# Six 512-token blocks per layer in place of eight 384-token ones, with scans for the decays and the attention stages spread over the steps

## The diff under test

- **Blocks.** A block is 512 tokens, four units: 6 blocks a layer, 192 steps, and each product matmul has 512 columns.
- **Decays.** `decay` replaces product, product_end and inverse: for each pair of heads one scan over 128 tokens gives `prod`, one scan backward over 127 tokens gives `inv`, from a reciprocal of four columns. All on DVE for every unit; q times `prod` and `p_last` are on POOL.
- **Order.** `PLAN` spreads a unit: decay five steps, scores three steps and mix one step ahead of its turn; units are four steps apart. In a step the order is turn, scores, mix, decay. Four units, and decay and scores of unit 4, stand ahead of the first product.
- **State.** The state's sums go to the second scores bank instead of the bank of the turned k. The last unit of a batch entry no longer turns k.
- **Data.** The first layer's weight tiles come through 11 buffers in the not yet used `y_all`, the second layer's through 4 in the units' buffers. The unit loads wait for `outputs_done`, and stand among the weight loads in SP's queue. `g32` has two buffers (four before), `g_hi` and `g_lo` three (four before).
- **Loops.** All loops are unrolled; the counts are constants. The output is stored as (3, 128, 3072).

```diff
+FIRST = (4, 4, 4, 4, 4, 4)
+SECOND = (4, 4, 4, 4, 4, 4)
...
+G32_RING, G_RING = 2, 3
+RAW_FIRST, RAW_SECOND = 11, 4
...
+        _u, _turn = STARTS[_n] + _j, FT * (_n - 1) + 13 - 4 * (SIZES[_n] - 1 - _j)
+        for _stage, _lag in (("decay", 5), ("scores", 3), ("mix", 1), ("turn", 0)):
+            PLAN.setdefault(_turn - _lag, []).append((_stage, _u))
+ORDER = ("turn", "scores", "mix", "decay")
+FIRST_PLAN = [("decay", 0), ("decay", 1), ("scores", 0), ("scores", 1), ("mix", 0), ("turn", 0), ("mix", 1), ("decay", 2),
+              ("turn", 1), ("scores", 2), ("mix", 2), ("decay", 3), ("turn", 2), ("scores", 3), ("mix", 3), ("turn", 3),
+              ("decay", 4), ("scores", 4)]
...
+            def load_unit(u):
+                if u >= 2:
+                    sp.wait_ge(outputs_done, u - 1)
...
+            load_unit(0)
+            load_unit(1)
+            sp.dma_start(slopes[:], alpha).then_inc(slopes_loaded, 16)
+            for i in range(4):
+                load_weights(i)
+            load_unit(2)
+            for i in range(4, 8):
+                load_weights(i)
+            load_unit(3)
...
+            def scale_q(u):
+                pool.wait_ge(prod_done, PAIRS * (u + 1))
+                pool.wait_ge(unit_loaded[u % 2], unit_count(u))
+                q = qka_of(u)[0:ROWS, 0]
+                nc.gpsimd.tensor_tensor(q, q, prod[0:ROWS], ALU.mult).then_inc(q_scaled, 1)
+                ge(pool, state_done, 2 * states_before(u - 1) if u >= 2 else 0)
+                nc.gpsimd.tensor_copy(p_last[0:ROWS, u % 2], prod[0:ROWS, :, CHUNK - 1]).then_inc(last_kept, 1)
...
+            splits = {("decay", 0): [0], ("decay", 1): [1, 2, 3]}
...
+            def decay(u):
...
+                for h in range(PAIRS):
+                    nc.vector.tensor_tensor_scan(prod[0:ROWS, h], al[:, h], zeros[0:ROWS], 1.0,
+                                                 ALU.mult, ALU.add).then_inc(prod_done, 1)
...
+                nc.vector.reciprocal(inv[0:ROWS, :, CHUNK - 1], prod[0:ROWS, :, CHUNK - 1]).then_inc(inv_begun, 1)
+                dve.wait_ge(inv_begun, u + 1)
+                for h in range(PAIRS):
+                    nc.vector.tensor_tensor_scan(inv[0:ROWS, h, CHUNK - 2::-1], al[:, h, CHUNK - 1:0:-1],
+                                                 zeros[0:ROWS, 0:CHUNK - 1], inv[0:ROWS, h, CHUNK - 1:CHUNK],
+                                                 ALU.mult, ALU.add).then_inc(inv_done, 1)
...
+                nc.vector.tensor_tensor(k, k, inv[0:ROWS], ALU.mult).then_inc(k_scaled, 1)
```

More of the change, by code:

```diff
@@ L359, in attention @@
-            def attention(turn, plan, first_unit):
-                for stage, j in plan:
-                    u = first_unit + j
-                    if stage == "product" and u == BY_POOL:
-                        product_stages(pool, turn, u, range(0, LEVELS))
-                    if stage == "inverse":
-                        scale_q(turn, u)
-            pool.wait_ge(pads_set[SPARE], 2)
-            attention(None, FIRST_PLAN, 0)
-            for i in range(RAW):
-                split_w(i)
@@ L390, in _ @@
-            run(pool, body)
+                    if s == 0:
+                        hidden_lo(0)
+                    for stage, u in plan_of(s):
+                        if stage == "decay":
+                            scale_q(u)
+                    if s + 1 < STEPS:
+                        hidden_lo(s + 1)
+                    if n == 0 and f + EARLY < FT:
+                        split_in(f + EARLY)
+                    if N1 - 1 <= n < BLOCKS - 1 and 5 <= f < 5 + KT:
+                        input_lo(n + 1, f - 5)
@@ new lines, in copy_y @@
+                if n == 0:
+                    act.wait_ge(w_lo_in_done, FT)
+                    wait_split_out(act, FT - 1)
+                if n >= N1:
+                    act.wait_ge(x2_lo_done, KT * (n - N1) + m + 1)
+                nc.scalar.activation(y_of(n, m), y_ps[m][:, 0:width(n)].rearrange("p (c t) -> p c t", t=CHUNK),
+                                     ACT.Copy).then_inc(y_copied[m], 1)
+            splits = {("decay", 1): [0, 1], ("scores", 0): [2], ("scores", 1): [3], ("turn", 0): [4], ("turn", 1): [5]}
@@ L465, in _ @@
+            for stage, u in FIRST_PLAN:
+                if stage == "scores":
+                    copy_k(u)
+                if stage == "mix":
+                    copy_outputs(u)
+                if stage == "turn":
+                    turn_hi(u)
+                for i in splits.get((stage, u), []):
                     split_w(i)
             for s in range(AHEAD):
-                relu_of(None, s)
-            def body(turn, n):
+                relu_of(s)
+            for n in range(BLOCKS):
@@ L492, in _ @@
-            run(act, body)
-            copy_y(None, 2 * BLOCKS - 1, 0)
-            copy_y(None, 2 * BLOCKS - 1, 2)
+                        copy_y(n - 1, 0)
+                        copy_y(n - 1, 2)
+                    for stage, u in plan_of(s):
+                        if stage == "scores":
+                            copy_k(u)
+                        if stage == "mix":
+                            copy_outputs(u)
+                        if stage == "turn":
+                            turn_hi(u)
@@ L497, in _ @@
+            copy_y(BLOCKS - 1, 2)
         @block.vector
@@ L616, in _ @@
             dve.wait_ge(slopes_loaded, 16)
             nc.vector.tensor_scalar(slopes[:], slopes[:], -1.0, 1.0, ALU.mult, ALU.add).then_inc(slopes_set, 1)
[L618 to L622 removed]
             dve.wait_ge(slopes_set, 1)
             for s in range(AHEAD):
[L625 to L627 removed]
+                activate(s)
@@ L642, in _ @@
-            run(dve, body)
-            copy_y(None, 2 * BLOCKS - 1, 1)
+                        copy_y(n - 1, 1)
+                    for stage, u in plan_of(s):
+                        if stage == "turn":
+                            turn_lo(u)
+                        if stage == "scores":
+                            mask(u)
+                        if stage == "mix":
+                            update_state(u)
+                        if stage == "decay":
+                            decay(u)
```

705 lines of the change are left out of this document (323 added, 382 removed).

## What the kernel has to compute

```python
for t in range(S):
    state = alpha[:, :, t, :, None] * state + np.einsum('bhd,bhe->bhde', k[:, :, t], v[:, :, t])
    y[:, :, t] = np.einsum('bhd,bhde->bhe', q[:, :, t], state)
x = y.transpose(0, 2, 1, 3).reshape(3072, 384)
h = x @ w_in                                  # 384 -> 2048
x = (np.maximum(h, 0) + slope * np.minimum(h, 0)) @ w_out   # 2048 -> 384
h = x @ w2_in
out = np.where(h >= 1, h, np.where(h <= -1, 0, (h + 1) ** 2 / 4)) @ w2_out
```

## Baseline

| | us |
|---|---|
| runs (3): median, lowest, highest | 1038.96, 1036.35, 1043.89 |
| the profiled execution's span | 1046.5 |
| PE busy, share of the span | 980.5, 94% |
| DVE busy | 525.3, 50% |
| POOL busy | 361.9, 35% |
| ACT busy | 318.0, 30% |

### Profiler output for the unedited kernel

One profiled execution on the slowest core, in us unless ns is written; L12 is line 12 of the kernel. 1 busy time (PEld: TensorE's weight loads), 2 busy tenths in 40 slices (PEclk: granted clock), 3 DMA queues, 4 the chain that ended last, 5 costly groups with the idle time before them and its releaser, 6 DMA issues.

```text
span 1046.5 us, 17070 instructions
## 1 busy us (share of the span) xinstructions
PE 980.5 (94%) x5970; PEld 961.8 (92%) x5970; DVE 525.3 (50%) x908; ACT 318.0 (30%) x673; POOL 361.9 (35%) x354
## 2 busy tenths in 40 slices
PE   7977799999999999989998999999999999999998
PEld 7877799898889898889897999999999999999998
DVE  8577666556457466367377244333333333333332
ACT  1332232222222222222232355333333333333232
POOL 4233332222232232223123287434343434333333
PEclk9888899998899898899899999999999999999999
DMA  5413211201111201302102032000000000000000
GB/s 136 106 61 91 61 31 31 53 9 32 41 22 34 56 2 31 58 4 54 37 1 76 1 107 90 2 23 1 24 1 23 0 23 0 23 0 23 0 24 23
DMA packets 14923, 37.02 MB, mean 35 GB/s; under 512 B 2224, under 2 KB 8368, under 8 KB 14864
## 3 DMA queue, kind: packets, MB, share of 16 engines
q1 hardware_dynamic: 14864, 36.19, 14.3%
HBM read 31.47 MB, written 4.72 MB: 35 GB/s over the span
## 4 chain that ended last, share of the span: by engine, by line
PE 76%; DVE 16%; issue 5%; DMA 1%; ACT 1%; POOL 1%; DVEq 0%; SPq 0%; POOLq 0%
PE h_ps L723 11%; PE h_ps L725 11%; PE h_ps L724 11%; PE y_ps L723 10%; PE y_ps L724 10%; PE y_ps L725 10%; DVE prod L218 4%; DVE inv L518 3%; PE a_ps L688 3%; PE a_ps L664 3%; DVE qka_sb L522 2%; DVE inv L515 2%; PE a_ps L684 2%; PE t_ps L658 1%; PE t_ps L674 1%
## 5 line engine op out<-in xcount | busy, mean ns | idle before, releaser
L350 POOL TENSOR_TENSOR g_lo<-g,g_hi 128x384 fp32r<-128x384 f32 x256 | 261.5, 1021 | 652.6 <-ACT g_hi L439 550.6
L433 ACT ACTIVATE g<-h_ps 128x384 f32<-128x384 f32 x256 | 126.0, 492 | 499.9 <-PE h_ps L725 499.9
L723 PE MATMUL h_ps<-x_lo,w_hi 128*128 128x384 f32 x768 | 269.6, 351 | 2.6 <-issue 2.6
L724 PE MATMUL h_ps<-x_hi,w_hi 128*128 128x384 f32 x768 | 262.9, 342 | 0.0
L725 PE MATMUL h_ps<-x_hi,w_lo 128*128 128x384 f32 x768 | 262.9, 342 | 0.0
L723 PE MATMUL y_ps<-g_lo,w_hi 128*128 128x384 f32 x768 | 259.2, 337 | 1.1 <-POOL g_lo L350 1.1
L724 PE MATMUL y_ps<-g_hi,w_hi 128*128 128x384 f32 x768 | 258.3, 336 | 0.0
L725 PE MATMUL y_ps<-g_hi,w_lo 128*128 128x384 f32 x768 | 257.7, 336 | 0.0
L576 DVE SCALAR_TENSOR_TENSOR g<-g 128x384 f32<-128x384 f32 x128 | 71.4, 558 | 244.8 <-ACT g L433 244.8
L723 PEld LDWEIGHTS h_ps<-x_lo,w_hi 128*128 128x128 f32 x768 | 148.4, 193 | 7.2 <-issue 5.8
L724 PEld LDWEIGHTS h_ps<-x_hi,w_hi 128*128 128x128 f32 x768 | 148.9, 194 | 0.0
(11 more groups left out here) (83 smaller groups left out, 708.1 us busy)
## 6 DMA issues: line engine op xcount, KB each, us to landing
qka_sb<-qka SPq DMA_DIRECT2D x44, 288.0 KB, 4.7
w_raw<-w SPq DMA_DIRECT2D x32, 384.0 KB, 3.0
y<-y_all SPq DMA_DIRECT2D x24, 192.0 KB, 1.9
v_sb<-v SPq DMA_DIRECT2D x23, 192.0 KB, 4.8
y_all<-qka SPq DMA_DIRECT2D x2, 288.0 KB, 8.7
qka_sb<-qka SPq DMA_DIRECT2D x2, 192.0 KB, 3.5
qka_sb<-qka SPq DMA_DIRECT2D x2, 96.0 KB, 2.5
y_all<-v SPq DMA_DIRECT2D x1, 192.0 KB, 9.3
```

The lines of the kernel that those rows point to most:

```text
L350: nc.gpsimd.tensor_tensor(g_lo[:, r], g32[:, r], g_hi[:, r].bitcast(F32), ALU.subtract).then_inc(g_lo_done, 1)
L433: nc.scalar.activation(g32[:, s % G_RING], h_ps[s % 2][:, 0:TOK], ACT.Relu, scale=-1.0 if s < SECOND else 0.5, bias=0.0 if s < SECOND else ...
L723: nc.tensor.matmul(out_, wh, lo, start=start, stop=False)
L724: nc.tensor.matmul(out_, wh, hi, start=False, stop=False)
```

## Forecast, written ahead of the run

PE was taken as the bound, with 89.8 us of waits and half clock. First product 60, products 783.4, attention 102.4, residual 15 and end 3.5 sum to 964.3; less 7.5 gives 957 us, range 912 to 1000.

## Timing with the edit

Run time went down by 5.4%.

| | before | changed |
|---|---|---|
| runs of that measurement: median, lowest, highest | 1041.17, 1036.35, 1043.89 | 983.90, 982.10, 984.82 |
| the profiled execution's span | 1046.5 | 983.1 |
| first product starts | 42.9 | 81.0 |
| PE busy, share of the span | 94% | 97% |

The ratio is 0.9458, with the interval 0.9425 to 0.9492: the change makes the kernel 5.4% faster. 957 was forecast, with 912 to 1000 as the range, so the time is inside it and 27 us above the forecast.

The account below looks back on a forecast made before the run.

Parts of the forecast that it names:

- the pace of the columns: Product matmuls on PE: 3456 of 512 columns at 226.7 ns, 783.4 us in all, 15.3 less than before.
- Rivals 1 (streaming): Product matmuls on PE at streaming pace, 213.3 to 216 ns each: 919 us, 909 with fewer waits; chance 0.17.
- 2 (in proportion): Product matmuls on PE slow in proportion to their columns, 231.1 ns each: 972 us; chance 0.10.
- the attention on PE: Attention matmuls in the body, after the first product starts: 102.4 us, 9.4 less than before.
- the waits removed: In the body, PE's 51.5 us of waits for k times `inv` go, with the half clock behind them.
- the residual: Waits and half clock left of the 89.8 us before: 15 us, bounds 5 and 45.
- POOL's queue: In the body, `g_lo` behind q times `prod` on POOL has 0.3 us slack; 0.5 us for 15 units, 7.
- The prediction's DVE path: In the body, the activation of step s+2 behind all eight scans: 11.0 us against 12.2 on PE.
- ahead of the first product: Loads, splits and first units' attention before the main loop: first product at 60 us against 42.9, bounds 53 and 75.
- The bound of 75: Upper bound in us for the first product's start, with scans at 0.95 us and half clock.
- the offset of 7.5 us: Whole kernel: the median of the runs lies 7.5 us under the profiled execution, so 964.3 became 956.8.
- Rival 3: DVE's scans and POOL's operations take turns; 19 units lose some 2 us each with half clock: 995 us; chance 0.13.
- Rival 4: Scans on DVE take 0.95 us, with half clock after each wait: 1088 us, slower than before; chance 0.05.

Follow-up runs that it names:

- the levels: The changed kernel with seven doubling levels and the old inverse in place of the scans, all on DVE: 1022.66 us, ratio 0.9836 to the kernel before.
- the last experiment: Changed kernel with longer idle matmuls, earlier decays, decays 3 and 4 before state updates, and unit 1's q ahead of POOL's splits: 951.80 us, ratio 0.9136.

## Review

### Why the prediction came out as it did

**Right: the pace of the columns.** 783.4 us rested on 13.3 ns over streaming for each instruction, whatever its width. 4.08 us for 18 matmuls is exactly that, and 384 columns, in the kernel with blocks of three units, still take 173.3. Rivals 1 (streaming) and 2 (in proportion) fell with it. By the rule of the Trainium skill that was weighed there (TensorE: Matmul & The Clock Gate, Back-to-back issue gap) the product total would have been 745.8 by the prediction's estimate, 38 us less than these starts give; the measurement decides against it.

**Right: the attention on PE.** 102.4 us were forecast. In the kernel whose body has no wait, the five blocks take 426.6 us, less 5 x 65.28 of products 100.2, and unit 4's mix, ahead of them, is another 3.4: 103.6.

**Right: the waits removed.** The 51.5 us for k times `inv` are gone from the body and the clock is 0.98 to 1.00 in it. Which part of the change did it is shown as well: spacing. Undone alone it costs 73 us, the scans 39, the width 12. These need not add up to the gain of 57: each is what its part is worth beside the two others, and the change also pays 38 us ahead of the first product. The unrolled loops, the weight buffers, the shorter rings and the state's new bank were not undone alone, so what they are worth is not shown; the prediction put the first three at nothing.

**Right in size by luck, wrong in place: the residual.** 15 us were forecast, 12.1 are there. I had 7 of them as POOL's queue (`g_lo` behind q times `prod`). PE waits for that 0.5 us in all, and that once, in the second layer. The 8.5 us that the earlier decay took away were on DVE: `x_lo` of a unit stands behind the next one's decay, and PE may not turn the next k into the same bank before it. The prediction's DVE path was worked out for the activation alone. That POOL's queue is close behind is shown by the levels, where it is late for 21.5 us.

**Wrong: the term "ahead of the first product".** 60 us forecast, 81.0 measured. The step that failed was that each stage of PE there was priced at its duration at full clock (scores 1.6, mix 3.4), with full-clock rows from the body, although the same text counts on pauses of PE between them. That costs 17 us, as the longer idle matmuls show. The trace of before had a sign of it: the clock is 0.88 over its 42.92 us ahead of the first product. The bound of 75 named half clock, and was itself too low. With the clock held, the chain's times nearly fit: decay of unit 2 at 28.5 forecast and 27.2 measured, first product at 60 forecast and 64.0 to 65.5 measured. Its links fit less well. The forecast let decay 2 wait for the unit's load; in the trace it stands directly behind the state update of unit 1, so that match is in part luck. And 1.6 to 3.3 us of the rest are idle matmuls that outlast what they cover. To change POOL's order, which the prediction also put into that chain, gains nothing that can be measured, at either clock.

**Wrong: the offset of 7.5 us.** It was taken off because before's profile stood so much above its median. The changed kernel's span is 0.8 under its median, so the step is 8.3 off. It was scatter and nothing that carries over to another kernel: later runs of before went up to 1047.5, with medians of 1039.7 to 1041.3, so an execution with a span of 1046.5 is at the upper end of what this kernel does. The two misses, 21.0 and 8.3, less 2.9 for the smaller residual and with the end 0.7 longer than forecast, are 27.1, all that lies between 956.8 and 983.9.

**Rival 3, DVE and POOL holding each other up,** is there in the trace, and what it costs is small but was not measured by itself. Four backward scans in the body of the changed kernel:

```profile
313.57 1.29 POOL L300 TENSOR_TENSOR qka_sb<-qka_sb,prod 112x512 f32<-112x512 f32 x1 [6.03 <-DVE prod L473]
313.74 3.90 DVE L480 TENSOR_TENSOR_SCAN inv<-qka_sb,inv,zeros 112x127 f32<-112x127 f32 x4
314.95 1.29 POOL L309 TENSOR_TENSOR g_lo<-g,g_hi 128x512 fp32r<-128x512 f32 x1
```

3.90 us in place of the 1.60 of the idle POOL. The first of the four alone lasts 2.78, to 316.52, just after POOL's `g_lo` has ended at 316.24; the three behind it go at their usual pace. The 2.3 us a unit are mostly inside the slack that the spacing leaves. What part they have in the wait for `x_lo` was not separated, but it is at most the 8.5 us of that wait: with the decay a step earlier the scans are still drawn out (one of them to 2.78) and PE has no wait left in the body. Ahead of the first product, where three decays are on PE's way, it adds 0.9 us to each (2.49 in place of 1.60).

**Rival 4, slow scans,** fell. The scans by tile (ns least, median, most, first and last start), beside the earlier trace rows:

```profile
L473 DVE TENSOR_TENSOR_SCAN prod<-qka_sb,zeros x96: 391/398/1455, 4.0 to 490.6; 112x128 f32<-112x128 f32 x96
L480 DVE TENSOR_TENSOR_SCAN inv<-qka_sb,inv,zeros x96: 448/452/3751, 5.6 to 494.7; 112x127 f32<-112x127 f32 x96
```

The medians are 0.398 and 0.452 us, as the two-input row of 0.394 had it. But the mechanism of that rival, DVE late and then half clock behind each wait, is just what the stages close together did, and they came out slower than before.

### What to carry to other kernels

Price the work of PE ahead of its main loop by the clock that it will have there: where other engines pause it for some us between short stages, either take half-clock durations or put idle matmuls in, which gave 16 us here. End them before the next stage's operands are there: where they outlasted these, the stage started 1.6 to 4.3 us late. When a wait of the bounding engine goes, first space the producer two steps ahead, and then make it faster: spacing was worth nearly twice what the scans were, and one more step of it another 9 us. Judge each instruction queued behind a moved stage, not only the one that the stage is for: the waits that were left or came new (`x_lo`, the copy of `y_ps`) were always for something small behind a long decay.

### What the runs showed of the hardware

- A scan over 128 elements on 112 partitions: four back to back in 1.36 us, some 0.33 from one to the next; backward over 127, four in 1.60 us, some 0.40. By their median records (0.398 and 0.452) a dependent operation for each element costs as much forward as a two-input product of the same size, 0.394, and 15% more backward.
- A DVE scan that reads two inputs in SBUF, beside POOL operations on SBUF: four took 1.60 us alone, 2.49 beside one POOL operation of 1.27 and a copy, 3.90 beside two of 1.29, and 4.75 for unit 1 in the last experiment. At 313.74 the first of the four ended 0.28 us after POOL's last, and only then the others ran. The forward ones took 1.36 where POOL was idle, and 2.41 beside a `g_lo` in the kernel with the decay one step earlier (from 318.32).
- The surplus over streaming is 13.3 ns for each matmul at 384 and at 512 columns, at full clock. At half clock none is seen: the starts of the first products of the changed kernel (81.57, 82.00, 82.42, 82.85, 83.28) are 0.43 us apart, and 512 columns at 1.2 GHz are 0.427.
- At half clock scores and mix take 2.08 and 6.6 us against 1.16 and 3.4. In the changed kernel the granted clock fell to half when PE had paused for 4.4 us, and stayed there through 20.1 us in which PE was busy for 20.07. In the execution of the kernel with the stages close together, whose work is the same up to there, it was full again from 27.6 to 33.7. With the same stages and idle matmuls in the pauses it was 1.00 up to the first product in one kernel, and 0.97 and 0.94 in two others, where it dropped once more behind a pause of 2.5 us; in the first kernel a pause of 2.5 us changed nothing.
